# Cross attention with two fp32 MLPs: another order of the reads, scores and weight loads in the attention steps

**Profiler page.** The page is one execution under the profiler, slowest core; times in us unless marked ns, Lnnn a source line. Parts: engine busy times, 40 slices in busy tenths (PEclk is TensorE's granted clock), DMA queues, the critical chain, the costliest instruction groups (busy, mean ns, idle before and its releaser), DMA issues.

```text
span 1439.1 us, 19990 instructions
## 1 busy us (share of the span) xinstructions
PE 1430.0 (99%) x7870; PEld 1162.5 (81%) x7870; DVE 778.8 (54%) x1258; ACT 527.2 (37%) x973; POOL 88.1 (6%) x77
## 2 busy tenths in 40 slices
PE   8999999999999999999999999999999999999999
PEld 7798777777777777777888888888888888888887
DVE  6874333334343434343766666666665656757655
ACT  7843332323232323233433334333333333334332
POOL 5611000002020000022000000000000000000000
PEclk9999999999999999999999999999999999999999
DMA  9821010102020202011211001010010101000000
GB/s 273 269 88 48 0 45 1 45 0 74 0 74 1 74 1 74 1 59 59 81 37 59 1 1 58 0 58 0 0 58 0 58 0 43 30 2 30 15 1 30
DMA packets 37304, 62.88 MB, mean 44 GB/s; under 512 B 4336, under 2 KB 27888, under 8 KB 34288
## 3 DMA queue, kind: packets, MB, share of 16 engines
q1 hardware_dynamic: 36960, 61.81, 12.9%
q10 hardware_dynamic: 272, 0.07, 0.0%
HBM read 39.85 MB, written 22.02 MB: 43 GB/s over the span
## 4 chain that ended last, share of the span: by engine, by line
PE 98%; ACT 2%; DVE 0%; issue 0%; POOL 0%; POOLq 0%
PE bank L25 31%; PE bank L26 30%; PE bank L27 30%; PE bank L570 3%; ACT a L787 1%; ACT xt L783 1%; PE bank L522 0%; PE bank L533 0%; PE bank L546 0%; PE bank L559 0%; PE bank L494 0%; PE bank L577 0%; DVE sum L1036 0%; ACT a L803 0%; ACT a2t L809 0%
## 5 line engine op out<-in xcount | busy, mean ns | idle before, releaser
L1126 DVE TENSOR_TENSOR ab<-ab,bank 128x512 f32<-128x512 f32 (+1 forms) x108 | 70.9, 657 | 248.1 <-PE bank L27 231.8
L940 ACT CAST gh<-g 128x512 fp32r<-128x512 f32 (+1 forms) x144 | 86.0, 597 | 307.2 <-DVE g L1189 307.2
L25 PE MATMUL bank<-abh,wo 128*128 128x512 f32 (+1 forms) x432 | 165.6, 383 | 0.0
L26 PE MATMUL bank<-abl,wo 128*128 128x512 f32 (+1 forms) x432 | 163.2, 378 | 0.0
L27 PE MATMUL bank<-abh,wo 128*128 128x512 f32 (+1 forms) x432 | 162.9, 377 | 0.0
L25 PE MATMUL bank<-ath,swh 128*128 128x512 f32 x384 | 149.4, 389 | 0.0
L26 PE MATMUL bank<-atl,swh 128*128 128x512 f32 x384 | 149.4, 389 | 0.0
L27 PE MATMUL bank<-ath,swl 128*128 128x512 f32 x384 | 149.4, 389 | 0.0
L1171 DVE TENSOR_TENSOR gl<-g,gh 128x512 fp32r<-128x512 f32 (+1 forms) x144 | 95.3, 662 | 87.0 <-ACT gh L940 86.9
L946 ACT ACTIVATE third<-bank 128x512 f32<-128x512 f32 (+1 forms) x144 | 82.6, 573 | 153.4 <-PE bank L27 153.3
L1177 DVE TENSOR_SCALAR mask<-third 128x512 uint8<-128x512 f32 (+1 forms) x144 | 59.2, 411 | 144.6 <-ACT third L946 144.6
(11 more groups left out here) (146 smaller groups left out, 2857.8 us busy)
## 6 DMA issues: line engine op xcount, KB each, us to landing
x_stage<-in_x_dram SPq DMA_DIRECT2D x32, 256.0 KB, 4.8
x_d<-y SPq DMA_DIRECT2D x8, 1024.0 KB, 5.0
x_raw<-x_d SPq DMA_DIRECT2D x8, 1024.0 KB, 6.3
out_dram<-y SPq DMA_DIRECT2D x7, 1024.0 KB, 4.5
at_d<-at SPq DMA_DIRECT2D x8, 512.0 KB, 3.6
at_raw<-at_d SPq DMA_DIRECT2D x8, 512.0 KB, 5.7
stage<-in_moe_w_in_dram SPq DMA_DIRECT2D x16, 256.0 KB, 4.4
stage<-in_moe_w_out_dram SPq DMA_DIRECT2D x16, 256.0 KB, 4.5
```

Of the source, the lines that this page charges most:

```text
L25: pe.matmul(out, w_hi, m_hi, start=first, stop=False)
L26: pe.matmul(out, w_hi, m_lo, start=False, stop=False)
L940: act.copy(gh[(first_g + f) % 3][:, 0:n], g[f % 2][:, 0:n]).then_inc(g_high, 1)
L1126: dve.tensor_tensor(ab[:, 0:n], ab[:, 0:n], hidden_bank(idx, f, 1)[:, 0:n], ALU.mult).then_inc(ab_done, 1)
```

**Old kernel.**

- median of 3 runs: 1441.12 us (1440.99 to 1441.23)
- the profiled execution's own time: 1440.92 us
- its span: 1439.1 us
- PE busy: 1430.0 us, 99%
- weight loads of PE (PEld) busy: 1162.5 us, 81%
- VectorE (DVE) busy: 778.8 us, 54%
- ScalarE (ACT) busy: 527.2 us, 37%
- GpSimd (POOL) busy: 88.1 us, 6%
- chain that ended last: PE 98%, ACT 2%
- TensorE's granted clock: full speed in all slices

**Computes.**

```python
# x: 8 x 8 x 512 x 64 (batch, head, token, d), state: 8 x 8 x 32 x 64, all float32
scores = scale * x @ state^T;  a = softmax(scores);  xread = a @ state
scores2 = scale * state @ x^T; a2 = softmax(scores2); sread = a2 @ x
y = concatenate([xread, sread], axis=2)      # -> 4608 tokens x 512
y = (y @ w_a) * (y @ w_b) @ w_out            # d_ff 1536
h = y @ w_in;  out = (h - tanh(h)) @ w_out2  # d_ff 2048
```

**Patch.** The reads of step i-2 are issued behind the first two transposes of x of step i; before, the reads of step i-1 were the last work of step i. The transposes of the scores move between the third and the fourth transpose of x, and the scores ahead of the transposes of a1. ScalarE and VectorE follow: `copy_a1` behind the copies of the scores on ScalarE, and on VectorE the first maximum of the states between the sum and the eps of the tokens. POOL rounds only the first part of w_out and takes no remainder between the attention steps. The loads of chunks 2 to 5 of w_a and w_b and of parts 2 to 5 of w_out are issued behind the last reads of the states; chunk 0 is loaded in two halves, and chunk 1 and parts 0 and 1 of w_out come later than before. KEEP goes from 5 to 1.

```diff
--- before.py
+++ after.py
@@ -47,7 +47,7 @@
     W2 = KC * P + DM
     SERIES_BELOW = 2.0 ** -6
     THIRD = 1.0 / 3.0
-    WARM, KEEP = 8, 5
+    WARM, KEEP = 8, 1
     assert H * D == DM and 2 * D == P and 4 * NS == P and S == BLK and B == 8 and KC == 4
     assert F1 == 2 * NCH and TAIL == 2 * P and F1 == 12 and F2 == 16
 
@@ -231,12 +231,12 @@
                 for u in range(KC):
                     if (i, u) == (0, 2):
                         note(("t", 0), stt_copied, 1)
+                    if i > 0 and u == KC - 1:
+                        for half in range(2):
+                            note(("s", i - 1, half), shifted, 2 * (i - 1) + half + 1)
                     note(("x", i, u), xt_copied, KC * i + u + 1)
                 if i in (1, 2):
                     note(("t", i), stt_copied, i + 1)
-            if 0 < i < B:
-                for half in range(2):
-                    note(("s", i - 1, half), shifted, 2 * (i - 1) + half + 1)
             if i > 0:
                 for half in range(2):
                     note(("a2", i - 1, half), a2t_copied, 2 * (i - 1) + half + 1)
@@ -272,9 +272,9 @@
                     sp.dma_start(x_stage[i % 2][:, 2 * u:2 * u + 2, :, :].rearrange("p h c d -> p h (c d)"),
                                  x_v[i, :, 2 * u:2 * u + 2, :]).then_inc(x_loaded[i % 2][u], 16)
 
-            def load_wab(c):
-                sp.dma_start(wab[:, c, :, 0, :], wa_v[:, c, :, :]).then_inc(wab_loaded[c], 16)
-                sp.dma_start(wab[:, c, :, 1, :], wb_v[:, c, :, :]).then_inc(wab_loaded[c], 16)
+            def load_wab(c, which=(0, 1)):
+                for w in which:
+                    sp.dma_start(wab[:, c, :, w, :], (wa_v, wb_v)[w][:, c, :, :]).then_inc(wab_loaded[c], 16)
 
             def store_at(j):
                 sp.wait_ge(at_dve, j + 1)
@@ -297,14 +297,14 @@
             for i in range(1, B + 1):
                 if i + 2 < B:
                     load_x(i + 2)
-                if i in (2, 4):
-                    load_wab(i // 2 - 1)
-                if i in (3, 4):
-                    load_wo(i - 3)
+
+                if i in (2, 3):
+                    load_wab(0, (i - 2,))
+                if i == 5:
+                    load_wo(0)
                 if i == B - 2:
-                    load_wo(2)
-                if i == B - 1:
-                    load_wab(2)
+                    load_wab(1)
+                    load_wo(1)
                 if 1 < i < B:
                     store_at(i - 2)
             def load_at(blk):
@@ -317,14 +317,17 @@
                 sp.dma_start(at_raw[:, :, :].rearrange("p q s -> p (q s)"), at_d[blk, :, :]).then_inc(at_loaded, 16)
 
 
-            load_wo(3)
+
+            sp.wait_ge(sread_mm, 2 * B)
+            load_wab(2)
+            load_wo(2)
             for c in range(3, NCH):
                 load_wab(c)
             load_at(0)
+            for k in range(3, F1 // 2):
+                load_wo(k)
             store_at(B - 2)
-            load_wo(4)
             store_at(B - 1)
-            load_wo(5)
 
             def store_y1(idx):
                 n = BLK if idx else TAIL
@@ -430,27 +433,22 @@
             for i in range(3):
                 unstage(i)
             for i in range(1, B - 1):
-
-                if i > 4:
-                    round_wo(i - 5)
                 normalise(i - 1)
-                if i > 4:
-                    wo_remainder(i - 5)
                 if i + 2 < B:
                     unstage(i + 2)
-            round_wo(2)
-
-            pool.wait_ge(max1_done, 2 * B - 3)
-            wo_remainder(2)
+            round_wo(0)
+
+            pool.wait_ge(inv2_ready, B - 1)
+            wo_remainder(0)
 
             pool.wait_ge(wab_loaded[0], 32)
             pool.wait_ge(sread_mm, 2 * (B - 1))
             pool.tensor_copy(wch[0][:, :, :, :], wab[:, 0, :, :, 0:P]).then_inc(wc_high, 1)
-            round_wo(3)
+            round_wo(1)
 
             pool.wait_ge(max1_done, 2 * B - 1)
-            wo_remainder(3)
-            for k in range(4, F1 // 2):
+            wo_remainder(1)
+            for k in range(2, F1 // 2):
                 split_wo(k)
 
             for f in range(LATE):
@@ -576,17 +574,21 @@
 
                 pe.matmul(sr_ps[:, 0:P], ident[:, :], ident[:, :], start=True, stop=True)
             for i in range(B + 1):
-                if i < B:
-                    if i == 0:
-                        x_transposes(0, (0, 1))
-                        state_transposes(0)
-                        x_transposes(0, (2, 3))
-                    else:
-                        x_transposes(i, range(KC))
-                    if i in (1, 2):
-                        state_transposes(i)
+                if i == 0:
+                    x_transposes(0, (0, 1))
+                    state_transposes(0)
+                    x_transposes(0, (2, 3))
+                elif i < B:
+                    x_transposes(i, (0, 1))
+                if i > 1:
+
+                    s_reads(i - 2)
                 if 0 < i < B:
+                    x_transposes(i, (2,))
                     score_transposes(i - 1)
+                    x_transposes(i, (3,))
+                if i in (1, 2):
+                    state_transposes(i)
                 if i == B:
                     for k in range(KEEP):
 
@@ -595,6 +597,8 @@
                     read_transpose(i - 2)
                 if i > 0:
                     a2_transposes(i - 1)
+                if i < B:
+                    scores(i)
                 if 1 < i < B:
                     a1_transposes(i - 2)
                 if i == B:
@@ -605,10 +609,7 @@
                     pe.wait_ge(at_act, B - 2)
                     pe.wait_ge(a2t_copied, 2 * (B - 1))
                     state_products(0)
-                if i < B:
-                    scores(i)
-                if i > 0:
-                    s_reads(i - 1)
+            s_reads(B - 1)
 
 
             pe.wait_ge(a2t_copied, 2 * B)
@@ -832,13 +833,14 @@
                     copy_a2(i - 1)
                     if i < B - 1:
                         exp_tokens(i - 1)
-                if i > 1:
+
+                copy_scores(i, (0, 1) if i < B - 1 else (1,))
+                if 1 < i < B - 1:
                     copy_a1(i - 2)
-
-                copy_scores(i, (0, 1) if i < B - 1 else (1,))
 
             exp_states(B - 1, 0)
             exp_states(B - 1, 1)
+            copy_a1(B - 3)
             copy_scores(B - 1, (0,))
             copy_reads(B - 2)
             copy_a2(B - 1)
@@ -1031,12 +1033,16 @@
                 dve.wait_ge(ring_mm, ring_count(key))
                 dve.tensor_copy(at[j % 2][:, 0, :], bank_of(key)[:, :]).then_inc(at_dve, 1)
 
-            def invert_tokens(i):
+            def sum_tokens(i):
                 dve.wait_ge(exp1_done, i + 1)
                 dve.reduce_sum(sum1[:, :], a1[i % 2][:, :, :].rearrange("p c (h n) -> p (c h) n", n=NS),
                                AX_X).then_inc(sum1_done, 1)
+
+            def eps_tokens(i):
                 dve.wait_ge(sum1_done, i + 1)
                 dve.tensor_scalar(eps1[:, :], sum1[:, :], EPS, SCALE, ALU.add, ALU.mult).then_inc(eps1_done, 1)
+
+            def invert_tokens(i):
                 dve.wait_ge(eps1_done, i + 1)
                 if i > 0:
                     dve.wait_ge(a1_ready, i)
@@ -1048,13 +1054,12 @@
                 dve.tensor_tensor(v, v, inv1[:, :].unsqueeze(2).to_broadcast([P, QC * H, NS]),
                                   ALU.mult).then_inc(a1_ready, 1)
 
-            def max_states(i):
-                for e in range(2):
-                    if i == B - 1 and e == 0:
-
-                        dve.wait_ge(st_mm, B)
-                        dve.tensor_reduce(bias2[:, 0:1], st_ps[0][:, :], AX_X, ALU.max, negate=True).then_inc(bias2_ready, 1)
-                        continue
+            def max_states(i, e):
+                if i == B - 1 and e == 0:
+
+                    dve.wait_ge(st_mm, B)
+                    dve.tensor_reduce(bias2[:, 0:1], st_ps[0][:, :], AX_X, ALU.max, negate=True).then_inc(bias2_ready, 1)
+                else:
                     dve.wait_ge(st_copied, 2 * i + (1 if i == B - 1 else e + 1))
                     dve.tensor_reduce(bias2[:, e:e + 1], st[:, e, :], AX_X, ALU.max, negate=True).then_inc(bias2_ready, 1)
 
@@ -1073,12 +1078,18 @@
                     read_remainder(i - 2)
                 if i > 0:
                     invert_states(i - 1)
-                if i > 1:
+                if 1 < i < B - 1:
                     copy_a1(i - 2)
                 if 0 < i < B - 1:
+                    sum_tokens(i - 1)
+                max_states(i, 0)
+                if 0 < i < B - 1:
+                    eps_tokens(i - 1)
+                max_states(i, 1)
+                if 0 < i < B - 1:
                     invert_tokens(i - 1)
-                max_states(i)
             scale_reads(B - 2)
+            copy_a1(B - 3)
             read_remainder(B - 2)
             eps_states(B - 1)
```

(2 more changed lines are left out.)

**Predicted.** TensorE (PE) was taken to bound the attention steps. Gains of about 1.0, 0.4, most of 0.75 and about 0.5 summed to 2.6 us, less 0.3, giving 1438.8 us, 8 in 10 between 1437.9 and 1440.6.

**Effect.** New time over old: 1.0029, so close to no change.

The changed kernel takes 1444.68 us (median of 8 runs, 1444.32 to 1446.8) where the kernel before takes 1440.95 us (1440.39 to 1441.23): a ratio of 1.0029 between the mean times, 95% interval 1.002 to 1.0038. It is slower by 0.29%; the medians are 3.7 us apart. Predicted were 1438.8 us.

The account below looks back on a forecast made before the run.

Parts of the forecast that it names:

- The sum of the gains: Attention steps up to the first GLU: gains totalling 2.6 us, before 0.3 taken off for tight dependencies.
- the tiny eps operation: Attention step from 50.62 to 58.26: eps took 0.88 us instead of 0.18 beside POOL's w_out remainder; its leaving wins 0.4.
- the five steps: Attention steps between 21.62 and 58.26: falling towards PE's 7.05 us wins about 1.0 us, the leaving remainder 0.4.
- the second step: Second attention step: first maximum of the states ahead of eps and reciprocal wins most of PE's 0.75 us wait.
- the last: Ahead of the last transposes: two keep-warm passes left of ten, a1 transposes fill most of that time; about 0.5 us won.
- The step that failed: First GLU block: second w_out remainder ends near 80, first user at about 82, just in time; no cost counted.
- The other side: First GLU block: PE waits for weights or w_out remainders some 4 us, time 1443 us; slower had chance 0.08.

**Why the prediction was wrong.**

The main cause: POOL's work on w_out, which rounds each of its six parts and takes the remainder (the two together are a split), was moved from a stretch where it hurt little to one where it hurts much. The change left five of the six remainders and four of the roundings to POOL between 76.5 and 98.5 us of the span, in the first GLU block. VectorE has little time to spare there, with the remainders of w_a and w_b, of the GLU's product, and the softmax of the last tokens: it was busy for 17.20 of those 22.00 us before the change and for 19.95 after. Its operations with two operands in SBUF that met one of POOL's already running stood until that was done: 3.43 us for one that took 1.23. VectorE's busy time in the block rose from 37.66 to 44.10 us for the same 56 instructions, PE waited for it, and the block grew from 53.05 to 59.52 us. With POOL's w_out work and the loads of w_out put back alone the block took 53.04 us again. With that part alone moved in the kernel before, the time was 1448.35 us against 1440.89. With nothing added to the kernel before but four more of POOL's remainders in that stretch, it was 1445.51 us.

Point by point:

- That PE bounds the attention steps and that a step can fall to 7.05 us: right. The steady step measured here takes 7.02 us, and PE is full in it.
- The sum of the gains, 2.6 us before a discount of 0.3 for tight dependencies: right. From the first a2 transposes to the first GLU matmul 54.17 us became 51.52, 2.65 us less, and the discount was not needed. Term by term: the five steps won 1.56 us where 1.4 was expected, the second step 0.54 where most of 0.75 was, and the last 0.50 where 0.5 was. Another 0.37 us lies ahead of the first a2 transposes (14.43 to 14.06 us); a kernel with the old order had as much or more of it (13.73 us), so it can't be put down to the order.
- That the tiny eps operation took 0.88 us in place of 0.18 because of POOL's w_out remainder, which would leave: right in size, wrong in the operation. That remainder ran from 50.17 to 52.54 us; the eps operation stands at 54.91, beside POOL's rounding of another part of w_out, an operation with one operand:

```profile
54.70 1.05 POOL L417 CAST wo<-stage 128x1024 fp32r<-128x1024 f32 x1
```

The rounding left the steps with the change too, so the step was won all the same. But the row already showed that each of POOL's operations on w_out, and not the remainders alone, can hold VectorE.

- The gains were added as if each stood alone, with 0.4 for taking POOL's remainders out: wrong in this, though not in the total. With the w_out work left in the attention steps the new order took 54.64 us for that stretch, and 1441.06 us in all. It won 0.89 us up to the sixth a2 transposes and lost 1.36 us behind them, where the remainders stand: one took VectorE's tiny eps operation to 1.75 us and put off copies of x for which PE waited 1.06 us. With the w_out work moved but the old order, 0.37 us were won. Only both together win 2.65.
- The step that failed: of POOL's splits in the GLU block the prediction asked only whether their results would be ready ("would end near 80, and its first user comes at about 82: just in time"). They were in time: that remainder ended at 78.90 us and was first used at 80.91. What such an operation costs VectorE beside it, and PE behind VectorE, stood in the sum at nothing; it measured 6.47 us. Yet the prediction had used that very effect in the other direction when it counted the eps operation of 0.88 us. The operations moved don't vanish; their hold on VectorE moves with them.
- The other side was named as 1443 us by PE waiting for weights or remainders for some 4 us. The time came out near that, but by another way, and that nearness is luck: every idle row of PE's matmuls within the block names VectorE, and with w_a and w_b still loaded late the block took 53.04 us.
- How much of it was the kind of operation and how much the place, which the prediction didn't ask: a copy in place of four of the remainders left 1.49 of the 6.47 us. With the last two splits moved behind the dense stretch, where VectorE has idle time, 3.16 us were left and the time was 1440.85 us.

The Trainium skill has the rule that decided this, on the page "SBUF — State Buffer", section "Who interferes with whom": whichever of the two engines starts first holds the other for the whole instruction. The measured 3.43, 2.06 and 1.23 us of one operation, beside a POOL remainder, a POOL copy and nothing, agree with it.

**What to carry to other kernels.**

When POOL's work is moved, ask what VectorE does at its new place, not only when its result is due: count VectorE's operations with two SBUF operands there, and price each by what is left of POOL's operation. Put such work beside operations with an operand in PSUM, or where VectorE has idle time, and reckon it dearest where VectorE has none to spare. Price parts of a change together when they share an engine: here, up to the first GLU matmul, neither the new order nor the moved w_out work won more than 0.4 us without the other.

**What was not expected of the hardware.**

- An operation on 2 elements per partition is held as well as a large one: 1.75 us beside a POOL remainder, until that ended, where it took 0.17 us on average in the steady steps of the kernel before.
- POOL is held in turn: its remainder took 3.25 us in place of 2.40, and its cast 2.04 in place of 1.04. In these rows the two engines, both with such work lined up, take turns, and both stretch.
- The moved work isn't priced by its amount. The same w_out work in the block made it 6.47 us longer in the new order of the attention steps and 8.20 us in the old. The splits of the last two parts cost 3.31 us of that between 88.6 and 98.5 us; in the kernel before, from 104.18 to 114.49 us, they cost PE nothing. Which of VectorE's operations they meet, and whether it has idle time behind them, decides.
- Where PE's waits were longest the clock fell as well. With the w_out work moved and the old order kept, PE stood idle for 1.03 and then for 2.34 us, and soon after the granted clock was 0.50 for 6.7 us. It cost little in that trace, since VectorE was busy for all of the 6.7 us and PE waited for it again behind them.
